# A routed transformer block whose program block is opened without GpSimd's closing drain

### What does this kernel compute?

```python
# q, k, v: 4 batches x 8 heads x 576 positions x 64, float32
scores = np.where(mask_by_blocks_of_64, q @ k.T / 8, -1e9)        # causal by blocks
attn_out = softmax(scores) @ v
x = attn_out.transpose(0, 2, 1, 3).reshape(2304, 512)
h = x @ w_in                                   # 512 -> 2048
x = (h - np.tanh(h)) @ w_out                   # 2048 -> 512
out = x.copy()
xc = x[(x @ w_skip) > 0]                       # only these tokens go on
logits = xc @ w_gate                           # 8 experts
e_idx, gate_w = argmax(logits), max(softmax(logits))
out[chosen] = xc + gate_w * (relu(xc @ w1[e_idx]) @ w2[e_idx])    # 512 -> 1024 -> 512
```

### What was edited?

```diff
-        block = ctx.enter_context(nc.Block())
+        block = ctx.enter_context(nc.Block(no_gpsimd_drain=True))
```

### What did one profiled run look like?

How to read it: one execution, slowest core, us unless ns; L and a number is a source line. 1 busy time by engine, 2 the same in 40 slices (tenths; PEclk the granted TensorE clock), 3 DMA queues, 4 the chain that set the end, 5 groups by cost and what they waited for, 6 DMA issues and landing times.

```text
span 861.9 us, 18529 instructions
## 1 busy us (share of the span) xinstructions
PE 821.1 (95%) x5980; PEld 707.1 (82%) x5981; DVE 472.5 (55%) x1238; ACT 317.5 (37%) x831; POOL 253.2 (29%) x315
## 2 busy tenths in 40 slices
PE   5999999988999999999999999999979899899993
PEld 3555555557999999999999999999977688688882
DVE  5878878866644344444443444544547263655661
ACT  4777677762121121221222212112134253654550
POOL 4677766677700101001010010100111333323332
PEclk9999999999999999999999999999988999999998
DMA  8244444312200000000000000000061553666553
GB/s 181 56 108 109 107 96 112 88 40 86 87 1 29 1 0 27 0 27 0 0 27 0 18 9 0 27 0 20 10 220 29 187 189 106 198 221 211 180 180 109
DMA packets 83004, 66.80 MB, mean 78 GB/s; under 512 B 62970, under 2 KB 62970, under 8 KB 82960
## 3 DMA queue, kind: packets, MB, share of 16 engines
q1 hardware_dynamic: 77824, 60.56, 24.3%
q0 software_dynamic: 3952, 5.37, 1.9%
q10 hardware_dynamic: 1184, 0.30, 0.2%
HBM read 60.59 MB, written 8.82 MB: 81 GB/s over the span
## 4 chain that ended last, share of the span: by engine, by line
PE 87%; DMA 4%; DVE 3%; issue 2%; ACT 1%; POOL 1%; ACTq 1%; POOLq 0%; DVEq 0%; SPq 0%
PE psum L1230 61%; PE psum L1160 6%; PE psum L1138 6%; PE psum L1109 6%; PE psum L1094 2%; PE psum L1266 2%; DMA w_half<-in_moe_w_dram 1%; PE psum L1274 1%; PE psum L1349 1%; PE psum L1315 1%; DMA lists<-rec,slot_i 1%; DMA xg_early<-out_dram,rec_early 1%; DMA rec_early<-lists 1%; ACT we L590 1%; DVE neg_max L781 1%
## 5 line engine op out<-in xcount | busy, mean ns | idle before, releaser
L687 ACT ACTIVATE tanh_h<-psum 128x288 f32<-128x288 f32 x128 | 52.5, 410 | 312.8 <-PE psum L1230 310.0
L1230 PE MATMUL psum<-x_hi,wi_hi 128*128 128x288 f32 x512 | 154.6, 302 | 3.3 <-DVE x_lo L829 1.6
L1230 PE MATMUL psum<-x_lo,wi_hi 128*128 128x288 f32 x512 | 151.8, 296 | 0.0
L1230 PE MATMUL psum<-x_hi,wi_lo 128*128 128x288 f32 x512 | 151.5, 296 | 0.0
L1230 PE MATMUL psum<-g_hi,wo_hi 128*128 128x288 f32 x512 | 150.9, 295 | 0.0
L1230 PE MATMUL psum<-g_hi,wo_lo 128*128 128x288 f32 x512 | 150.9, 295 | 0.0
L1230 PE MATMUL psum<-g_lo,wo_hi 128*128 128x288 f32 x512 | 150.7, 294 | 0.0
L951 DVE TENSOR_TENSOR g<-psum,tanh_h 128x288 f32<-128x288 f32 x128 | 58.4, 456 | 141.5 <-ACT tanh_h L687 139.8
L493 POOL DMA_INDIRECT lists<-rec,slot_i x24 | 23.5, 980 | 373.2 <-DVE slot_i L886 324.7
L469 POOL TENSOR_SCALAR probs<-probs,row_inv 128x384 f32<-128x384 f32 (+2 forms) x96 | 97.7, 1027 | 59.2 <-DVE row_inv L788 59.2
L1230 PEld LDWEIGHTS psum<-x_hi,wi_hi 128*128 128x128 f32 x512 | 96.8, 189 | 4.2 <-issue 4.2
(11 more groups left out here) (178 smaller groups left out, 1308.1 us busy)
## 6 DMA issues: line engine op xcount, KB each, us to landing
w_half<-in_moe_w_dram SPq DMA_DIRECT2D x64, 512.0 KB, 4.5
q_rows<-in_q_dram SPq DMA_DIRECT2D x32, 144.0 KB, 3.0
out_dram<-x_rows SPq DMA_DIRECT2D x24, 192.0 KB, 2.1
k_rows<-in_k_dram SPq DMA_DIRECT2D x30, 144.0 KB, 3.3
v_rows<-in_v_dram SPq DMA_DIRECT2D x32, 128.0 KB, 2.3
w_raw<-in_moe_w_in_dram SPq DMA_DIRECT2D x16, 256.0 KB, 3.6
w_raw<-in_moe_w_out_dram SPq DMA_DIRECT2D x16, 256.0 KB, 2.6
v_rows<-in_v_dram SPq DMA_DIRECT2D x32, 16.0 KB, 2.4
```

The lines of the kernel that those rows point to most:

```text
L687: act.activation(tanh_h[:, f % 2, :], h_ps[:, f % 2, 0:CH], ACT.Tanh).then_inc(tanh_done, 1)
L1230: mm = pe.matmul(dst, w, m, start=(first and n == 0), stop=(last and n == 2), skip_group_check=True)
```

### How long did it take before?

| what | before |
|---|---|
| time, median of 3 runs | 861.54 us (861.46 to 863.36) |
| the profiled execution's own time | 863.56 us |
| span of the profiled execution | 861.9 us |
| PE busy | 821.1 us (95%), 5980 instructions |
| PE weight loads busy | 707.1 us (82%) |
| DVE busy | 472.5 us (55%) |
| ACT busy | 317.5 us (37%) |
| POOL (GpSimd) busy | 253.2 us (29%), 315 instructions |
| indirect DMAs issued by GpSimd to list tokens | 24, 980 ns each |
| chain of work that ended last | PE 87%, DMA 4%, DVE 3%, issue 2%, POOL 1% |

### Faster or slower?

The edit saved 0.7% of the run time.

| what | before | after |
|---|---|---|
| time, median | 862.0 us (4 runs, 861.46 to 863.36) | 856.62 us (4 runs, 854.95 to 856.76) |
| the profiled execution's own time | 863.56 us | 856.68 us |
| span of the profiled execution | 861.9 us | 854.9 us |
| PE busy | 821.1 us | 820.5 us |
| GpSimd's last scatter | 852.46 to 853.45 us | 851.70 to 852.69 us |

The ratio of the times is 0.993, with a 95% interval of 0.9915 to 0.9944. The kernel became faster by 0.7%, some 6 us. On every engine the instructions of the bodies are the same and stand in the same order.

What follows compares the result with a forecast made beforehand. The prediction took TensorE to bound the kernel nearly everywhere, untouched by the change, and GpSimd's exposed drain to lie on the path that sets the end: 861.54 - 4.5 = 857.0 us, range 855.0 to 861.0 us.

Steps and rivals of the forecast that it cites:

- The change acts only behind the last instruction of the bodies.: End of the program: no engine computes there, so whatever is removed shortens the end; 8.45 us follow GpSimd's last scatter.
- GpSimd is through its waits 3.16 us after the start of its last scatter.: Kernel's end: waits over at about 855.6 us, by the tile before, leaving 6.3 us for drain, barrier and program's end.
- The barrier takes up to 1.8 us, there and back.: Closing barrier, which stays: two steps between engines of 0.9 us each, read from VectorE's last product to the scatter's start.
- 4.5 us for the drain.: GpSimd's closing drain: what the barrier leaves of the 6.3 us, all exposed because GpSimd arrives last.
- about 6 us go: Program's end: if the barrier costs far less, up to about 6 us go and the time is 855.5 us.
- 857.0 us.: Whole kernel: the forecast time, 861.54 us before the change less 4.5 us for the drain.
- The strongest way to no gain is that the drain finds an empty queue and returns at once.: GpSimd's drain: barrier and program's end own the 6.3 us, time stays 861.5 us; chance of within 0.3%: 0.24.

### Why was the prediction right in its outcome, and which of its terms was off?

The main cause of the gain is that GpSimd's drain stood alone on the path that sets the end, and took 6.20 us. In the trace of the kernel before it starts at 855.4 us, when GpSimd is through its last wait, and the drains of the other four engines have ended by 851.6 us. With only the drain put back into the changed kernel, the time was 861.8 us again, a ratio of 0.9992 to the kernel before, and the drain took 6.20 us again.

- **"The change acts only behind the last instruction of the bodies."** Right. Of the 7.0 us between the two profiled spans, 6.2 us went behind GpSimd's last scatter, where 8.45 us had been and 2.2 us are left. TensorE is busy for 821.1 and 820.5 us, and the instructions are the same.
- **"GpSimd is through its waits 3.16 us after the start of its last scatter."** Right within 0.15 us: a tiny memset set as a mark behind the last wait started 3.02 us after the scatter. The 3.16 us were taken from the tile before, whose next row had the end of the loop's pass in front of it.
- **"The barrier takes up to 1.8 us, there and back."** This is the step that missed: it took 0.2 us. The prediction took 0.9 us, the distance from VectorE's last product to the scatter that waits for it, as the price of one step between engines, and doubled it. Most of that distance is GpSimd's own preparation of the indirect transfer and no semaphore: its semaphore step comes 0.03 us after the product's end, and 0.53 + 0.18 us of issue stand behind it.
- **"4.5 us for the drain."** Mis-sized by what the barrier was given too much: it measured 6.20 us. The prediction's higher case, "about 6 us go", was the right one by mechanism.
- **"857.0 us."** The time is 856.62 us, and that it lies so near is in part luck. The term for the drain was 1.7 us too small. Against that, the sum started from a median of 861.54 us, and four runs of the kernel before have theirs at 862.0 us; and the two medians differ by 5.4 us, 0.8 us less than went at the end of the profiled span. By the ratio the gain is 6.0 us, with an interval of 4.8 to 7.3 us, which holds both figures.
- **"The strongest way to no gain is that the drain finds an empty queue and returns at once."** Its premise was true and its conclusion false. Every transfer had landed, and the drain still took 6.20 us. A second drain right behind it took 0.13 us. What a drain pays for is how many transfers GpSimd has issued since the drain before, although they have landed. By the gaps between marks that is 0.13 us + 0.082 us for each: drains behind 0, 1, 25 and 75 transfers took 0.13, 0.23, 2.18 and 6.28 us. From that line two more were forecast before they ran: 4.15 us for 49 transfers, measured 4.14; and 0.2 us for 1, measured 0.21. Drains without marks, behind 3, 15, 25 and 75 transfers, took 0.30, 1.28, 2.11 and 6.20 us, the same 0.082 us for each.

The pieces of the step from VectorE to GpSimd stand in the chain of waits of the kernel before (start, duration, what). The product ends at 851.55 us, L314 is GpSimd's semaphore step, and the scatter starts at 852.46 us:

```profile
851.59 0.02 POOLq L314
...
851.70 0.53 issue
...
852.28 0.18 issue
```

That the cost goes by transfers, and not by packets, time or the kind of transfer, is borne out by two stretches. 25 transfers with about 896 packets of the queue, in 405 us, cost 2.05 us above the base, and 49 with about 3008 packets, in 212 us, cost 4.01 us: 0.082 us for each transfer in both, but 2.3 and 1.3 ns for each packet. Of the 25 transfers 2 were plain ones and the others indirect, and of the 49 transfers 16 were plain. What GpSimd does within the drain isn't shown by any row.

### What carries over to other kernels?

Where the last row of the timeline ends well before the span does, take off the landing of the last transfer, and look at what closes the program. If GpSimd has issued many DMAs and waits for the last of each kind on a semaphore, its closing drain adds nothing to the order of that work, and here it cost in proportion to all the DMAs since the drain before; if it has to stay, a drain in a stretch in which GpSimd waits anyway takes the price off the end (2.18 us hidden there, 6.28 us down to 4.14 us at the end). An instruction that the timeline leaves out may still have a row: asked for the line of the block's end, the trace of the kernel before gives the drain's 6.20 us and the barrier behind it, before any experiment. Two tiny instructions of the same engine set around it gave 6.28 us, so they price it within 0.1 us, but the end of such a mark doesn't tell when the sequencer went on: the barrier began while the last mark still ran.

### What did the hardware show that was not expected?

A drain of GpSimd behind 75 transfers, all landed, took 6.20 us, and 0.13 us between marks with none issued since the last. It isn't constant but grows by 0.082 us with each transfer.

The Trainium skill's page "VectorE: DVE Perf Modes", section "The DRAIN you can't avoid", tells of drains from the runtime's preamble and postamble that take about 12 ns, constant, on all five engines. The drains at the end of this program's block are its own, and that figure can't be carried over to them: SyncE's took 0.013 us, but VectorE's 0.65, ScalarE's 0.68, TensorE's 3.93 and GpSimd's 6.20 us. Only GpSimd's was on the path that sets the end.

The closing barrier of five engines, on the other hand, hardly shows: 0.2 us from the end of GpSimd's drain to the end of the span.
